# Mixture of experts: a third buffer for the w1 pieces, the early part of the next weights split at the end of the trip before, and the router's search moved to other slots

**Profile.** One profiled execution on the slowest core, in us unless ns is written; L12 is line 12 of the kernel. 1 busy time (PEld: TensorE's weight loads), 2 busy tenths in 40 slices (PEclk: granted clock), 3 DMA queues, 4 the chain that ended last, 5 costly groups with the idle time before them and its releaser, 6 DMA issues. The chain is left out here.

```text
span 1128.8 us, 23203 instructions
## 1 busy us (share of the span) xinstructions
PE 1081.6 (96%) x8082; PEld 969.9 (86%) x8082; DVE 649.8 (58%) x1831; ACT 464.5 (41%) x1137; POOL 463.3 (41%) x422
## 2 busy tenths in 40 slices
PE   5999999679999999999999999999999999999997
PEld 4888788569988998898889888988998899889986
DVE  6887877574454546454565456545555564545463
ACT  4777777013324332433343343334332433243333
POOL 2766400036225622562354246324631563246224
PEclk9999999659999999999999999999999999999999
DMA  5888654123011401230222023111301130113012
GB/s 125 211 221 213 180 143 108 23 76 94 10 39 47 121 0 37 60 107 0 64 85 55 19 55 102 28 37 46 103 17 37 46 111 9 37 46 121 0 37 74
DMA packets 135618, 83.26 MB, mean 74 GB/s; under 512 B 83920, under 2 KB 118736, under 8 KB 135568
## 3 DMA queue, kind: packets, MB, share of 16 engines
q1 hardware_dynamic: 128928, 60.86, 20.3%
q0 software_dynamic: 6640, 21.76, 6.2%
HBM read 70.02 MB, written 12.58 MB: 73 GB/s over the span
## 5 line engine op out<-in xcount | busy, mean ns | idle before, releaser
L920 POOL TENSOR_TENSOR hT_lo<-g,hT_hi 128x384 fp32r<-128x384 f32 x128 | 138.8, 1084 | 382.9 <-ACT hT_hi L984 382.7
L1252 DVE SCALAR_TENSOR_TENSOR g<-neg,minus_slope,g 128x384 f32<-128x384 f32 x128 | 87.1, 680 | 186.5 <-ACT neg L981 185.5
L1318 PE MATMUL b_bank<-yT_hi,wi_hi 128*128 128x384 f32 x512 | 176.5, 345 | 0.0
L1320 PE MATMUL b_bank<-yT_hi,wi_lo 128*128 128x384 f32 x512 | 172.3, 336 | 0.0
L1319 PE MATMUL b_bank<-yT_lo,wi_hi 128*128 128x384 f32 x512 | 171.8, 336 | 0.0
L1318 PE MATMUL b_bank<-wo_hi,hT_hi 128*128 128x512 f32 x384 | 154.4, 402 | 0.7
L1320 PE MATMUL b_bank<-wo_hi,hT_lo 128*128 128x512 f32 x384 | 151.7, 395 | 0.0
L1319 PE MATMUL b_bank<-wo_lo,hT_hi 128*128 128x512 f32 x384 | 151.3, 394 | 0.0
L984 ACT ACTIVATE hT_hi<-g 128x384 fp32r<-128x384 f32 x128 | 67.2, 525 | 179.0 <-DVE g L1252 179.0
L980 ACT ACTIVATE g<-b_bank 128x384 f32<-128x384 f32 x128 | 62.5, 488 | 166.9 <-PE b_bank L1320 153.8
L1084 DVE TENSOR_TENSOR onehot<-best,digit_thresholds 128x1536 bf16<-128x1536 f32 (+2 forms) x76 | 127.2, 1689 | 1.3
(11 more groups left out here) (188 smaller groups left out, 2113.8 us busy)
## 6 DMA issues: line engine op xcount, KB each, us to landing
w_stage<-in_moe_w_dram SPq DMA_DIRECT2D x134, 256.0 KB, 3.2
arena<-in_q_dram SPq DMA_DIRECT2D x24, 256.0 KB, 3.7
arena<-in_k_dram SPq DMA_DIRECT2D x24, 256.0 KB, 4.5
arena<-in_v_dram SPq DMA_DIRECT2D x24, 256.0 KB, 3.7
x_rows<-arena SPq DMA_DIRECT2D x24, 256.0 KB, 2.8
stage<-in_moe_w_in_dram POOLq DMA_DIRECT2D x16, 256.0 KB, 4.3
stage<-in_moe_w_out_dram POOLq DMA_DIRECT2D x16, 256.0 KB, 4.1
arena<-in_v_dram SPq DMA_DIRECT2D x16, 32.0 KB, 2.7
```

The lines of the kernel that those rows point to most:

```text
L920: pool.tensor_tensor(hT[1][:, s % 3, :], g32[:, s % 2, :], hT[0][:, s % 3, :].bitcast(F32), ALU.subtract).then_inc(t_gr, 1)
L1252: dve.scalar_tensor_tensor(g32[:, s % 2, :], neg[:], minus_slope[:, g:g + 1], g32[:, s % 2, :], ALU.mult, ALU.add).then_inc(t_ga, 1)
L1318: pe.matmul(dst, stat[0], mov[0], start=first, stop=False)
L1320: return pe.matmul(dst, stat[1], mov[0], start=False, stop=last_)
```

**Timings so far.**

| | before |
|---|---|
| span of the profiled execution | 1128.8 us |
| time of the profiled execution | 1130.59 us |
| PE busy | 1081.6 us (96%) |
| PEld (weight loads, beside PE) busy | 969.9 us (86%) |
| DVE (VectorE) busy | 649.8 us (58%) |
| ACT (ScalarE) busy | 464.5 us (41%) |
| POOL (GpSimd) busy | 463.3 us (41%) |
| mean granted TensorE clock | 0.979 of full speed |

**Computes.**

```python
def _moe_ref(x, w_gate, w1, w2):            # x is the attention's output, 3072 x 512; 8 experts, F = 1024
    cap = N // E                            # 384
    flat = (x @ w_gate).flatten()
    for idx in np.argsort(-flat):           # greedy: best (token, expert) pairs first
        tok, e = idx // E, idx % E
        if assigned[tok] >= 0 or counts[e] >= cap:
            continue
        assigned[tok] = e
        counts[e] += 1
    for e in range(E):
        mask = assigned == e
        out[mask] = np.maximum(x[mask] @ w1[e], 0.0) @ w2[e]
    return out

def _moe2_ref(x, w_in, w_out, alpha):       # 512 -> 2048 -> 512
    h = x @ w_in
    g = np.maximum(h, 0.0) + alpha * np.minimum(h, 0.0)
    return g @ w_out
```

**Patch.** The two-buffer activation scratch of the dense layer (`g32`, `neg`) now shares its place in memory with a third pair of buffers for w1 (`w1_third`), which holds piece 2; pieces 3 to 7 alternate between the two old pairs, piece 3 in the pair that piece 0 had. Piece 2 of the next trip is rounded by ScalarE after the last low half of the dense layer (`t_gr`) and ahead of its output copies, and subtracted by GpSimd ahead of the stores. ScalarE rounds piece 3 after the Relu of slot 0 and piece 4 after that of slot 1 (each was a slot later, and pieces 2 and 3 stood ahead of the Relu), and GpSimd's subtraction for piece 3 stands after the three stores, in the next trip. The steps of the search stand, nearly all, one to three places earlier in `ORDER`; the first half of the second digit's table moves from `h` 2 of a trip to the last place (`a` 23) of the trip before, with one more before the loop, and its second half from `h` 3 to `h` 0.

```diff
@@ -681,8 +681,11 @@
             xT = [sbuf(f"xT_{n}", [P, DC, CAP], F32R, ctx) for n in ("hi", "lo")]
             yT = [sbuf(f"yT_{n}", [P, DC, CAP], F32R, ctx) for n in ("hi", "lo")]
             hT = [sbuf(f"hT_{n}", [P, 3, CAP], F32R, ctx) for n in ("hi", "lo")]
-            g32 = sbuf("g32", [P, 2, CAP], F32, ctx)
-            neg = sbuf("neg", [P, CAP], F32, ctx)
+            with ExitStack() as dense:
+                g32 = sbuf("g32", [P, 2, CAP], F32, dense)
+                neg = sbuf("neg", [P, CAP], F32, dense)
+            w1_third = [sbuf(f"w1_third_{n}", [P, DC, P], F32R, ctx) for n in ("hi", "lo")]
+            sbuf("rest_of_dense", [P, 3 * CAP - 2 * DC * P], F32, ctx)
             st1 = sbuf("w1_stage", [P, 2, DC, P], F32, ctx)
             st2 = sbuf("w2_stage", [P, 2, DM], F32, ctx)
             w1s = [sbuf(f"w1_{n}", [P, 2, DC, P], F32R, ctx) for n in ("hi", "lo")]
@@ -777,6 +780,10 @@
 
             block = ctx.enter_context(nc.Block())
             LAG = 2
+
+            def w1_at(n, c):
+                return w1_third[n][:] if c == 2 else w1s[n][:, c % 2 if c < 2 else (c + 1) % 2]
+
             LINKS = 50
 
 
@@ -792,19 +799,19 @@
             FINAL = 2 * len(LOOP_SHIFTS)
             RI = FINAL + 2
             NEXT = 2
-            READY = [("h", 23), ("a", 23), ("h", 3), ("a", 2), ("a", 4), ("a", 6), ("h", 10), ("a", 9), ("a", 10), ("h", 14),
-                     ("h", 15), ("h", 17), ("h", 19)]
-            SUMMED = [("a", 22), ("a", 23), ("h", 4), ("h", 5), ("a", 5), ("a", 7), ("h", 11), ("h", 12), ("a", 11), ("a", 12),
-                      ("h", 16), ("a", 16)]
-            HALF = {0: ("h", 22), 2: ("h", 2), 4: ("a", 3), 6: ("h", 8), 8: ("a", 10), 11: ("a", 14)}
+            READY = [("h", 22), ("h", 23), ("h", 0), ("a", 0), ("a", 2), ("a", 4), ("h", 8), ("a", 8), ("a", 9), ("h", 13),
+                     ("h", 14), ("a", 14), ("a", 16)]
+            SUMMED = [("a", 20), ("a", 21), ("h", 2), ("h", 3), ("h", 6), ("h", 7), ("h", 10), ("h", 11), ("a", 10), ("a", 11),
+                      ("h", 15), ("h", 18)]
+            HALF = {0: ("h", 21), 2: ("a", 23), 4: ("a", 1), 6: ("a", 6), 8: ("a", 9), 11: ("a", 13)}
             assert len(SUMMED) == RI and len(READY) == RI + 1
             PARTS = {o: [k for k in range(RI + 1) if READY[k] == o] for o in ORDER}
             HALVES = {o: [k for k in HALF if HALF[k] == o] for o in ORDER}
-            assert all(ORDER.index(HALF[k]) <= ORDER.index(READY[k]) for k in HALF)
+            assert all(k == NEXT or ORDER.index(HALF[k]) <= ORDER.index(READY[k]) for k in HALF)
             SUMS = {o: [k for k in range(RI) if SUMMED[k] == o] for o in ORDER}
             for k in range(RI):
                 assert ORDER.index(READY[k]) <= ORDER.index(SUMMED[k])
-                assert k + 1 == NEXT or ORDER.index(SUMMED[k]) <= ORDER.index(HALF.get(k + 1, READY[k + 1]))
+                assert ORDER.index(SUMMED[k]) <= ORDER.index(HALF.get(k + 1, READY[k + 1]))
             LISTED = ORDER.index(READY[RI]) + 2
             GATHER = next(s for s in range(SLOTS) if ORDER.index(("h", s)) >= LISTED)
             TRANSPOSE = {ORDER[len(ORDER) - 2 * n - 1]: CT - n for n in range(1, CT + 1)}
@@ -878,7 +885,7 @@
 
                 def split_w1(r, c):
                     pool.wait_ge(t_w1h, FC * r + c + 1)
-                    pool.tensor_tensor(w1s[1][:, c % 2], st1[:, c % 2], w1s[0][:, c % 2].bitcast(F32), ALU.subtract).then_inc(t_w1, 1)
+                    pool.tensor_tensor(w1_at(1, c), st1[:, c % 2], w1_at(0, c).bitcast(F32), ALU.subtract).then_inc(t_w1, 1)
 
                 def split_w2(r, c):
                     pool.wait_ge(t_w2h, FC * r + c + 1)
@@ -899,7 +906,6 @@
                 split_w2(0, 0)
                 split_w2(0, 1)
                 split_w1(0, 2)
-                split_w1(0, 3)
 
                 def store_rows(r, c):
                     pool.wait_ge(t_o[c % 2], r + 2 if c % 2 else 2 * r + 3 + c // 2)
@@ -908,6 +914,7 @@
                                             bounds_check=N - 1, oob_is_err=False).then_inc(t_sc, 16)
 
                 def trip(r, last):
+                    split_w1(r, 3)
                     for c in range(2, FC):
                         if c + 2 < FC:
                             split_w1(r, c + 2)
@@ -926,10 +933,8 @@
                             store_rows(r, c)
                     else:
                         split_w1(r + 1, 2)
-                        store_rows(r, 0)
-                        split_w1(r + 1, 3)
-                        store_rows(r, 2)
-                        store_rows(r, 1)
+                        for c in (0, 2, 1):
+                            store_rows(r, c)
 
                 with pool.Fori(0, NE - 1) as r:
                     trip(r, False)
@@ -940,7 +945,7 @@
 
                 def hi_w1(r, c):
                     act.wait_ge(t_ld1[c % 2], 16 * (FC // 2 * r + c // 2 + 1))
-                    act.activation(w1s[0][:, c % 2], st1[:, c % 2], ACT.Copy).then_inc(t_w1h, 1)
+                    act.activation(w1_at(0, c), st1[:, c % 2], ACT.Copy).then_inc(t_w1h, 1)
 
                 def hi_w2(r, c):
                     act.wait_ge(t_ld2[c % 2], 16 * (FC // 2 * r + c // 2 + 1))
@@ -954,6 +959,7 @@
                 hi_w1(0, 1)
                 hi_w2(0, 0)
                 hi_w2(0, 1)
+                hi_w1(0, 2)
                 for c in range(CT):
                     hi_x(0, c, FIRST_X[c])
                 with act.Fori(0, NE) as r:
@@ -967,12 +973,12 @@
                                 act.activation(yT[0][:, d, :], psY[d][:, 0:CAP], ACT.Copy).then_inc(t_yh, 1)
                         if what == "h":
                             act.wait_ge(t_h, SLOTS * r + s + 1)
-                        if what == "h" and s < 2:
-                            hi_w1(r, s + 2)
                         if what == "h" and s < FC:
                             act.wait_ge(t_y, used(r, s - 3))
                             act.activation(hT[0][:, s % 3, :], psH[s % 2][:, 0:CAP], ACT.Relu).then_inc(t_hh, 1)
-                            if 4 <= s + 2 < FC:
+                            if s < 2:
+                                hi_w1(r, s + 3)
+                            elif 3 <= s < FC - 2:
                                 hi_w1(r, s + 2)
                         elif what == "h":
                             g = s - FC
@@ -990,6 +996,8 @@
                             hi_w2(r + 1, 1)
                         if (what, s) in TRANSPOSE:
                             hi_x(r + 1, TRANSPOSE[what, s])
+                    act.wait_ge(t_gr, 2 + GC * (r + 1))
+                    hi_w1(r + 1, 2)
                     act.wait_ge(t_free, r + 1)
                     for c in range(0, CT, 2):
                         act.wait_ge(t_y, used(r, SLOTS - 2, c + 1))
@@ -1224,6 +1232,7 @@
                 exchange(1, 1, lambda n: n, link)
                 for c in range(1, CT):
                     lo_x(0, c, FIRST_X[c])
+                exchange_half(1, 2, lambda n: n, link)
                 dve.wait_ge(t_par, 16)
                 dve.tensor_scalar(minus_slope[:], slope[:], -1.0, None, ALU.mult).then_inc(t_tab, 1)
                 dve.wait_ge(t_tab, 2)
@@ -1240,7 +1249,7 @@
                             link_loop(dve.tensor_copy(idx_now[:], idx_next[:]), at)
                             dve.sem_inc(t_now, 1)
                         for k in HALVES[what, s]:
-                            exchange_half(r + (2 if k < NEXT else 1), k, at)
+                            exchange_half(r + (2 if k <= NEXT else 1), k, at)
                         for k in PARTS[what, s]:
                             exchange(r + (2 if k < NEXT else 1), k, at)
                         if what == "h" and s < FC:
@@ -1328,7 +1337,7 @@
                         pe.wait_ge(t_mr, GC * r + s - FC - 1)
                     for d in range(DC):
                         if s < FC:
-                            stat = [w[:, s % 2, d, :] for w in w1s]
+                            stat = [w1_at(n, s)[:, d, :] for n in range(2)]
                             mov = [x[:, d, :] for x in xT]
                         else:
                             if s == FC:
```

**Forecast.** TensorE was taken to bound the loop, so only its waits could give time back: 3.3 + 1.5 - 1.2 - 1.5, about 2 us gained, perhaps 3, forecasting 1127.0 us, range 1124.0 to 1131.0.

**After the run.** Run time went up by 0.66%.

| | before | after |
|---|---|---|
| median | 1130.17 us (6 runs) | 1138.17 us (6 runs, 1136.96 to 1140.01) |
| ratio | | 1.0066, 95% interval 1.0053 to 1.0078 |
| span and time of the profiled execution | 1128.8, 1130.59 us | 1135.5, 1137.31 us |
| mean granted TensorE clock | 0.979 | 0.980 |

What follows compares the result with a forecast made beforehand.

Steps and rivals of the forecast that it cites:

- The wait for w1 piece 2 at the start of a trip: Ahead of the third block of hidden rows: a TensorE wait of 0.4 us, eight times, removed, giving about 3.3 us.
- The wait for the dense layer's low half at the end of a trip: Last sum, behind busy VectorE: waits 2.9 us in eight times; moving the search forward was counted to give 1.5 us.
- Two table halves around the trip's start: VectorE, ahead of the third block's low half: 0.1 to 0.3 us per trip lost, plus about 1.5 us once, first trip.
- every other moved step of the search: Search steps away from the trip's start and very end: the prediction's sum gave them no term.
- The way to the other side: VectorE's second half meets GpSimd's work, 2.83 us every trip; TensorE waits about 1 us, not 0.4; about 1134 us; slower 0.14.

**Why the prediction was wrong.**

1127.0 us was predicted, about 2 us below the kernel before; 1138.17 us was measured, 8.0 us above it. The cause of the slowdown is the moved search, not the third w1 buffer. With the search put back to its old slots and the rest of the change kept, the kernel took 1125.84 us, 4.6 us below the kernel before; with the moved search alone in the old kernel it took 1141.33 us, 10.6 us above. Their sum is 6.0 us; the other 2 us of the change were not taken apart.

In what follows h s is the block of matmuls that makes the hidden rows of slot s of a trip, and a s the block that sums them into the output. The search for the next expert runs beside them: VectorE writes a table in two halves, TensorE counts it.

- **The wait for w1 piece 2 at the start of a trip, counted as 3.3 us: right, and a little small.** The change takes away 0.30 us of it in seven trips. With the third buffer and the search at its old slots, h 1 and h 2 together fell by 0.47 us in each trip, 3.8 us (h 1 from 2.43 to 2.08 us).
- **The wait for the dense layer's low half at the end of a trip, counted as 1.5 us: right, and too small.** The count of the search's first digit and the last sum, a 23, fell by 0.18 and 0.14 us, 2.6 us in eight trips.
- **Two table halves around the trip's start, counted as 0.1 to 0.3 us a trip: right.** In the changed kernel h 1 and h 2 together take 0.17 us more than with the search at its old slots, in each trip but the first (2.13 against 2.08 us, 2.20 against 2.08 us). In the first trip, where 1.5 us were expected once, h 1 took 3.22 us against 2.13 us in the others, 1.1 us.
- **The step that failed: every other moved step of the search was taken to be free.** The sum had terms for the start and the very end of a trip only, and put the rest at nothing without a reason. Two places that it never looked at cost 13.1 us in eight trips: a 6, the block ahead of the last sum of the expert's part, grew from 2.18 to 2.98 us, and a 20, the block ahead of the first digit's count, from 2.08 to 2.93 us.
- **At a 20** TensorE counts a table whose second half VectorE has just begun. The half had moved one slot forward, which the prediction saw as a gain at the trip's end, but the count had moved two slots forward, so that one block of TensorE's stands between them in place of two. On VectorE the half stands behind the low half of the next tokens, and that behind ScalarE. With the count alone one block later, a 20 went from 2.93 back to 2.08 us and the kernel from 1138.17 to 1129.37 us. That is the larger of the two parts. The wait is 0.55 us in five trips and 1.3 us in three: in those three, and in no other, the first half of the same table took 4.5 us in place of 1.76 beside GpSimd's work. In the old kernel with the moved search alone it did so in five trips, and those are the five in which a 20 took 3.4 us.
- **At a 6** the low half of the last w2 piece had 0.6 us to spare before. The change took this away twice. A table half on VectorE now runs beside GpSimd's subtraction, which took 1.92 us in place of 1.29; with the half moved away the subtraction was at 1.29 us again and a 6 fell by 0.63 us (the half cost 0.55 us at h 10 in its new place). And the 0.62 us of counting matmuls between a 5 and a 6 had gone to an earlier slot; with them back as well, the rest of 0.26 us was gone. The Trainium skill (GPSIMD Engine Reference, 8. Key points) says that GpSimd shares its SBUF interfaces with VectorE and contends with VectorE instructions of two SBUF inputs; the table half is such an instruction, and the trace agrees, with 1.92 against 1.29 us for the same subtraction.
- **The way to the other side, as the prediction put it,** was VectorE's second half meeting GpSimd's work at the start of the trip, 1134 us. The collision came, but 30 us later in the trip, and with GpSimd as the one that was held up. At the start of the trip the half took its 1.75 us.

What stays open: how much of the first digit's 0.55 us is the VectorE step ahead of it that took 1.43 us beside GpSimd's subtraction, in place of 0.62 us, was read from the trace only. That the long first halves make the three long waits is read from the traces as well; no run moved that half alone.

**What to carry to other kernels.**

A step that moves in a schedule of several engines is not priced by its own length but by the slack of what stands beside it in the new place and of what it used to cover in the old one: here 0.62 us of counting had hidden a chain that nothing in the list of waits named, because it was in time. Before moving background work, read for each moved step how long its input has been ready when it is used, and which other engine's work on the path runs beside it. Where a change has two parts, time each alone: one was worth 4.6 us and the other cost more than twice that.

**What the runs showed of the hardware.**

When a table half on VectorE and GpSimd's subtraction overlapped, the one that had started first kept its time, with one kind of exception, and the other stood nearly still. In the changed kernel the table half began at 1049.64 and took its usual 1.76 us, and the subtraction, begun at 1050.61, took 1.92 us: its usual 1.29 and 0.63 more, out of 0.79 us of overlap. In the kernel before, at the end of a trip, the subtraction began first and the table half at 1005.23 took 2.83 us: 1.76 and 1.07 more, out of 1.21 us of overlap.

```profile
1005.15 1.29 POOL L885 TENSOR_TENSOR w_lo<-w_stage,w_hi 128x512 fp32r<-128x512 f32 x1
```

GpSimd's scattered stores were held too. In the changed kernel the first two stores of a trip began at 1019.04 and 1021.33, each while a table half ran; the halves kept 1.76 and 1.75 us, the stores took 1.99 and 1.94 us. With the search at its old slots, where no half ran beside them, the same two took 1.02 and 0.99 us.

The exception: in the eight traces the order of the starts failed to decide it only where a gather or store of GpSimd was still running as the half began, and a subtraction stood close behind it. In the kernel before, the half at 1022.08 fell into a store; it began 0.48 us ahead of the next subtraction and still took 4.64 us, while that subtraction and the one behind it took 1.30 and 1.29 us. In the changed kernel such a half took 4.5 us in three trips, where it began 0.43 us after the gather, and 1.76 us in five, where it began 0.35 or 0.36 us after it; what decides between the two was not tested.
